# The end of the first expert layer: slot, table and pad steps placed among its last tiles

### What does this kernel compute?

```python
def _moe2_ref(x, expert_emb, tau, w1, w2):
    xn = x / (np.linalg.norm(x, axis=-1, keepdims=True) + 1e-06)
    en = expert_emb / (np.linalg.norm(expert_emb, axis=-1, keepdims=True) + 1e-06)
    logits = xn @ en.T / tau
    expert_idx = np.argmax(logits, axis=1)
    ...
    gate_w = probs[np.arange(N), expert_idx]
    for e in range(E):
        mask = expert_idx == e
        out[mask] = gate_w[mask, None] * (np.maximum(x[mask] @ w1[e], 0.0) @ w2[e])

def reference(**kwargs):
    ...
    x = attn_out.reshape(B * S, D)
    x = _moe_ref(x=x, **moe_kwargs)      # first expert layer, the same with x @ w_gate for logits
    return _moe2_ref(x=x, **moe2_kwargs) # second expert layer
```

### What does the change do?

- The last group's steps `own`, `slot` and `slot_int` follow `advance` at once in the body of tile 107; in all other groups they stay spread over the tile.
- The final table's steps stand between VectorE's pieces of tiles 107 and 108; the cast of the turned table to integers alone stays behind the last tile.
- SyncE writes all nine pads of this layer (ScalarE had four of them); the one behind all regions is issued first, as it needs no count.
- The full tiles are found from `kept`, a copy of the counts taken before the latest group is added, and their steps are spread over tiles 100 to 102 instead of 100 and 101; SyncE waits for the sends of one group less before it loads them.
- In the first layer's own table, made at the end of the attention, the same steps run in a row as before, but the pad behind all regions goes first.

`first + TURN * loops` is 100, so `unrolled` is 100 and `last_slots` is 107.

```diff
     k.taken = sb("taken", [P, E + 1])
+    k.kept = sb("kept", [P, E])
...
-    def vec_make(self, dve):
-        nc, k, st = self.nc, self.k, self.steps
...
-        def did(name, ins):
-            st.did(name, ins)
-            st.wait(dve, 0, name)
-
-        did("pads", nc.vector.tensor_copy(self.pads[:], nxt))
-        did("count", nc.vector.tensor_tensor(self.cnt[:], nxt, k.first_slot[:], ALU.subtract))
...
-        did("wexp", nc.vector.tensor_scalar(self.columns[:, 1:2], self.expert[:], float(E - 1),
-                                            float(EXP_SIZE[self.layer]), ALU.min, ALU.mult))
-        dve.wait_ge(self.in_rows, 1)
-        did("rows", nc.vector.tensor_copy(k.tiles[:, self.layer], self.turned.rearrange("p (w t) -> p w t", w=2)))
+        for name in names:
+            self.steps.wait_before(dve, 0, name)
+            if name == "pads":
+                ins = v.tensor_copy(self.pads[:], nxt)
+            elif name == "count":
+                ins = v.tensor_tensor(self.cnt[:], nxt, k.first_slot[:], ALU.subtract)
+            elif name == "up":
+                ins = v.tensor_scalar(self.up[:], self.cnt[:], float(TS - 1), None, ALU.add)
+            elif name == "int":
+                ins = v.tensor_copy(self.ints[:], self.up[:])
...
+            elif name == "wexp":
+                ins = v.tensor_scalar(self.columns[:, 1:2], self.expert[:], float(E - 1),
+                                      float(EXP_SIZE[self.layer]), ALU.min, ALU.mult)
+            else:
+                dve.wait_ge(self.in_rows, 1)
+                ins = v.tensor_copy(k.tiles[:, self.layer], self.turned.rearrange("p (w t) -> p w t", w=2))
+            self.steps.did(name, ins)
...
-    def fill(self, eng, region, experts, behind):
+    def fill_behind(self, eng, region):
+
+        eng.dma_start(region[E * CAP:ROWS, :].rearrange("(p i) c -> p i c", i=SS),
+                      self.k.empty[:]).then_inc(self.filled, 16)
+
+    def fill(self, eng, region, experts):
 
         self.steps.wait(eng, 0, "pads")
         for e in experts:
             at = eng.value_load(self.pads[0:1, e:e + 1], min_val=0, max_val=ROWS - TS)
             eng.dma_start(region[bass.ds(at, TS), :].rearrange("(p i) c -> p i c", i=SS),
-                          self.k.empty[:]).then_inc(self.filled, 16)
-        if behind:
-            eng.dma_start(region[E * CAP:ROWS, :].rearrange("(p i) c -> p i c", i=SS),
                           self.k.empty[:]).then_inc(self.filled, 16)
 
...
             if name == "count":
-                ins = v.tensor_tensor(self.cnt[:], k.next_slot[:, 1, :], k.first_slot[:], ALU.subtract)
+                ins = v.tensor_tensor(self.cnt[:], k.kept[:], k.first_slot[:], ALU.subtract)
...
-            table.fill(sp, k.region[0], range(0, E), True)
+            table.fill_behind(sp, k.region[0])
+            table.fill(sp, k.region[0], range(E))
...
-            table.vec_make(dve)
+            table.vec(dve, *table.STEPS)
...
-        self.slotting = Steps(sem("slotting"), ["ranks", "advance", "own", "slot", "slot_int"])
+        self.slotting = Steps(sem("slotting"), ["ranks", "kept", "advance", "own", "slot", "slot_int"])
...
+        elif name == "kept":
+            ins = nc.vector.tensor_copy(self.k.kept[:], nxt)
         elif name == "advance":
             ins = nc.vector.tensor_tensor(nxt, nxt, self.ranks_ps[:, GS * E:(GS + 1) * E], ALU.add)
...
-        sent_ahead = (first + TURN * loops + OFF) // GT - 3
+        unrolled = first + TURN * loops
+        sent_ahead = (unrolled + OFF) // GT - 4
+        last_slots = GT * (NG + 1) + 1 - OFF
...
-            table.fill(sp, k.region[1], range(0, E // 2), True)
+            table.fill_behind(sp, k.region[1])
+            table.fill(sp, k.region[1], range(E))
             table.wait_filled(sp)
...
             pipeline(act, body)
-            table.fill(act, k.region[1], range(E // 2, E), False)
...
-                making = isinstance(j, int) and j == first + TURN * loops
+                step = j - unrolled if isinstance(j, int) and j >= unrolled else None
+                end = j - last_slots if isinstance(j, int) and j >= last_slots else None
...
-                route((("unit",), (), ("logits", "scale")), (("hot",), ("ranks", "advance"), ()))
+                slots = ("ranks", "kept", "advance", "own", "slot", "slot_int")
+                now, later = (6, 6) if end == 0 else (3, 4)
+                route((("unit",), (), ("logits", "scale")), (("hot",), slots[:now], ()))
+                if end == 0:
+                    router.slotting.wait(dve, NG - 1, "advance")
+                    table.vec(dve, "pads")
                 if has(j, 0):
                     low_h(j, h, 0)
-                if making:
-                    full.vec(dve, "count", "int", "whole", "rows")
+                if step == 0:
+                    full.vec(dve, "count")
+                if step == 1:
+                    full.vec(dve, "weighted", "gone")
+                if end == 1:
+                    table.vec(dve, "steps", "ends")
                 if at == 2 and e is not None:
                     split.vec_low_piece(dve, e, cur, 3)
-                route((("away",), ("divisor", "floor"), ("best",)), (("exp_sum",), ("own",), ()))
+                route((("away",), ("divisor", "floor"), ("best",)), (("exp_sum",), slots[now:later], ()))
                 if has(j, 0):
                     low_h(j, h, 1)
-                if making:
-                    full.vec(dve, "ends", "passed", "expert")
+                if step == 0:
+                    full.vec(dve, "int", "whole")
+                if step == 1:
+                    full.vec(dve, "nth", "start", "weights", "early")
+                if end == 0:
+                    table.vec(dve, "count", "up")
+                if end == 1:
+                    table.vec(dve, "passed", "expert")
                 if has(j, -1):
                     low_x(j + 1, 1 - par)
                 if has(j, 0) and early(j):
                     note(j, h, turn)
                 if at == 1 and e is not None:
                     split.vec_low_piece(dve, e, cur, 0)
-                route((("real",), ("inverse", "power"), ("gaps",)), (("exp_eps",), ("slot",), ()))
+                route((("real",), ("inverse", "power"), ("gaps",)), (("exp_eps",), slots[later:later + 1], ()))
                 if has(j, 0):
                     low_h(j, h, 2)
-                if making:
-                    full.vec(dve, "weighted", "gone", "nth")
+                if step == 0:
+                    full.vec(dve, "rows", "ends")
+                if step == 2:
+                    full.vec(dve, "ahead", "upto")
+                if end == 0:
+                    table.vec(dve, "int", "shifted")
+                if end == 1:
+                    table.vec(dve, "gone", "nth")
                 if has(j, 1) and early(j - 1):
                     result(j - 1, 1 - par)
                 elif has(j, 1):
                     add(j - 1, 1 - par, cur if at else 1 - cur, (at - 1) % GT * SS)
                 if at == 1 and e is not None:
                     split.vec_low_piece(dve, e, cur, 1)
-                route((("unit_inv",), (), ("ranked",)), (("gate",), ("slot_int",), ()))
+                route((("unit_inv",), (), ("ranked",)), (("gate",), slots[later + 1:], ()))
                 if has(j, 0):
                     low_h(j, h, 3)
-                if making:
-                    full.vec(dve, "start", "weights", "early")
-                if isinstance(j, int) and j == first + TURN * loops + 1:
-                    full.vec(dve, "ahead", "upto", "from", "taken")
+                if step == 0:
+                    full.vec(dve, "passed", "expert")
+                if step == 2:
+                    full.vec(dve, "from", "taken")
+                if end == 0:
+                    table.vec(dve, "tiles", "left")
+                if end == 1:
+                    table.vec(dve, "offset", "start", "start_min", "wexp")
                 route(((), (), ("winner",)))
                 if at == 1 and e is not None:
                     split.vec_low_piece(dve, e, cur, 2)
@@ -2083,8 +2132,7 @@
             dve.wait_ge(hot_cleared, 7 + OFF)
             low_x(0, 0)
             pipeline(dve, body)
-            router.slotting.wait(dve, NG - 1)
-            table.vec_make(dve)
+            table.vec(dve, "rows")
```

More of the change, by code:

```diff
@@ L895, in __init__, with vec @@
         self.in_rows = ctx.enter_context(nc.semaphore(f"{name}_in_rows"))
-    def vec_make(self, dve):
-        nc, k, st = self.nc, self.k, self.steps
+    def vec(self, dve, *names):
+        nc, k, v = self.nc, self.k, self.nc.vector
         nxt = k.next_slot[:, self.layer, :]
-        def did(name, ins):
-            st.did(name, ins)
-            st.wait(dve, 0, name)
-        did("pads", nc.vector.tensor_copy(self.pads[:], nxt))
-        did("count", nc.vector.tensor_tensor(self.cnt[:], nxt, k.first_slot[:], ALU.subtract))
[L907 to L924, removed]
```

(35 more changed lines are left out.)

### What did one profiled run look like?

The page is one execution under the profiler, slowest core; times in us unless marked ns, Lnnn a source line. Parts: engine busy times, 40 slices in busy tenths (PEclk is TensorE's granted clock), DMA queues, the critical chain, the costliest instruction groups (busy, mean ns, idle before and its releaser), DMA issues. The chain is left out here.

```text
span 1859.4 us, 65000 instructions
## 1 busy us (share of the span) xinstructions
PE 1808.8 (97%) x18846; PEld 1629.1 (88%) x18847; DVE 1414.6 (76%) x3610; ACT 1247.8 (67%) x2907; POOL 795.4 (43%) x1120
## 2 busy tenths in 40 slices
PE   6899999999999999999999999999799999999998
PEld 5788888888888888889888888988699999999997
DVE  5789998889888537888888777777467777767676
ACT  1677777788887637777777777776355555555554
POOL 0033333367664523555455455544243333333333
PEclk9999999999999979999999999999899999999999
DMA  7022222233343221322322111111211111111110
GB/s 295 18 85 83 83 88 63 76 114 118 123 134 95 75 68 42 82 70 80 83 70 67 46 50 47 43 37 31 66 58 50 47 50 40 51 46 51 46 50 25
DMA packets 108829, 132.23 MB, mean 71 GB/s; under 512 B 16430, under 2 KB 86202, under 8 KB 108736
## 3 DMA queue, kind: packets, MB, share of 16 engines
q1 hardware_dynamic: 79232, 83.91, 16.2%
q0 software_dynamic: 19456, 38.20, 6.1%
q10 hardware_dynamic: 10048, 8.92, 1.7%
HBM read 90.41 MB, written 42.65 MB: 72 GB/s over the span
## 5 line engine op out<-in xcount | busy, mean ns | idle before, releaser
L1995 DVE SCALAR_TENSOR_TENSOR hT_l<-ps_hidden,hT_l 128x512 f16<-128x512 f32 x436 | 300.0, 688 | 126.9 <-ACT hT_l L1930 119.0
L2328 DVE SCALAR_TENSOR_TENSOR hT_l<-ps_hidden,hT_l 128x512 f16<-128x512 f32 x388 | 268.3, 691 | 161.4 <-ACT hT_l L2285 154.7
L2285 ACT ACTIVATE hT_l<-ps_hidden 128x512 f16<-128x512 f32 x388 | 231.6, 597 | 207.7 <-PE ps_hidden L2226 207.5
L1930 ACT ACTIVATE hT_l<-ps_hidden 128x512 f16<-128x512 f32 x436 | 260.2, 597 | 157.2 <-PE ps_hidden L1860 150.8
L1860 PE MATMUL ps_hidden<-xT_l,W 128*128 128x256 f16 x2616 | 358.1, 273 | 1.1 <-DVE xT_l L1990 1.1
L2367 POOL DMA_INDIRECT out<-out_rows_l,out_slots_l x194 | 188.4, 971 | 350.2 <-DVE out_rows_l L2336 311.5
L1875 PE MATMUL ps_y<-W,hT_l 128*128 x1744 | 323.9, 279 | 0.2 <-DVE hT_l L1995 0.2
L2226 PE MATMUL ps_hidden<-xT_l,W 128*128 128x256 f16 x2328 | 319.3, 274 | 1.0 <-DVE xT_l L2314 1.0
L1620 POOL DMA_INDIRECT rows<-grp_rows,grp_slots x210 | 210.0, 1000 | 184.3 <-ACT grp_rows L1564 59.3
L721 POOL DMA_INDIRECT rows<-att_rows,att_slots x192 | 189.7, 988 | 229.4 <-ACT exps L1264 90.3
L2240 PE MATMUL ps_y<-W,hT_l 128*128 x1552 | 276.6, 273 | 0.2 <-DVE hT_l L2328 0.2
(11 more groups left out here) (253 smaller groups left out, 2919.5 us busy)
## 6 DMA issues: line engine op xcount, KB each, us to landing
x_l<-rows SPq DMA_DIRECT2D x206, 130.0 KB, 2.1
w_chunk<-in_moe_w SPq DMA_DIRECT2D x34, 512.0 KB, 4.5
W<-in_kv SPq DMA_DIRECT2D x24, 512.0 KB, 13.0
q<-in_q SPq DMA_DIRECT2D x48, 256.0 KB
size_chunk<-in_moe_w SPq DMA_DIRECT2D x18, 512.0 KB, 4.0
w_chunk<-in_moe_w ACTq DMA_DIRECT2D x16, 512.0 KB, 3.9
rows<-grp_rows,grp_slots POOLq DMA_INDIRECT x210, 2.4
out<-out_rows_l,out_slots_l POOLq DMA_INDIRECT x194, 2.3
```

The source lines that it names most:

```text
L1930: nc.scalar.activation(hT[:, p, 0, :], psH[:, (HP * h + p) % HB, :], ACT.Relu).then_inc(h_high, 1)
L1995: nc.vector.scalar_tensor_tensor(out=hT[:, p, 1, :], in0=psH[:, (HP * h + p) % HB, :], scalar=0.0, in1=hT[:, p, 0, :], op0=ALU.max, op1=AL ...
L2285: nc.scalar.activation(hT[:, p, 0, :], psH[:, p, :], ACT.Relu).then_inc(h_high, 1)
L2328: nc.vector.scalar_tensor_tensor(out=hT[:, p, 1, :], in0=psH[:, p, :], scalar=0.0, in1=hT[:, p, 0, :], op0=ALU.max, op1=ALU.subtract).then ...
```

### What were the times without the change?

| | us |
|---|---|
| median of 3 runs (lowest, highest) | 1861.44 (1859.93, 1862.42) |
| the profiled execution, its own time | 1861.18 |
| the profiled execution, its span | 1859.4 |
| PE busy | 1808.8 (97%) |
| DVE busy | 1414.6 (76%) |
| ACT busy | 1247.8 (67%) |
| POOL busy | 795.4 (43%) |
| tiles 0 to 108 in the first expert layer, tiles 0 to 96 in the second | |

### What was expected?

TensorE was taken to bound the kernel, so its idle time counts. Hole 6.8, first full tile's load 1.3 and clock 1 sum to 9.1 us less: 1852.5 us, range 1849.3 to 1856.5.

### What happened to the run time?

Faster: a run takes 0.52% less time than it did.

The kernel after took 1850.78 us (median of 5 runs, 1849.88 to 1852.91), the kernel before 1861.44 us (5 runs, 1859.38 to 1862.42): 10.66 us less, a ratio of 0.9948 with the 95% interval 0.9935 to 0.9962. A second time, beside new runs of before, after took 1850.72 us (5 runs) and before 1858.05 us (8 runs): ratio 0.9961, interval 0.9947 to 0.9975. The first profiled execution of after took 1852.91 us and its span is 1851.2 us, 8.2 us less than the 1859.4 us of before.

The account below looks back on a forecast made before the run.

Parts of the forecast that it names:

- The hole: Between the two expert layers: pads written under the last two tiles let the next first load leave at about 1306, 6.8 us less.
- The load of the first full tile: At the first full tile: counts one group older let its load leave sooner, cutting TensorE's 1.58 us wait by 1.3 us.
- The clock: Start of the second layer's real work: a shorter hole may keep the clock high, about 2 us, one chance in two, so 1 us.
- Small steps before the last hidden piece: End of the first layer: two VectorE steps of about 0.2 us delay the last hidden piece by 0.3 to 0.4 us.
- The rival that these steps starve TensorE: Unrolled tiles: slot and early-tile steps ahead of VectorE's hidden pieces lose 1 us on six tiles, nothing won, 1867 us; slower: 0.02.

### Why was the prediction right, and which terms were off?

The predicted 1852.5 us (1849.3 to 1856.5) held 1850.78 us, and the forecast of faster was right. In what follows a turn is the transposition of rows that begins a tile, and the rank matmul is the one that counts a group's rows by expert. Main cause: in the kernel before, nine tiles of empty rows (the pads) were written only after the first expert layer's last tile, and their landing ended the layer. Now eight of them are written under the last two tiles and the ninth, which needs no count, 25 us sooner still. That and the table made between the tiles shorten the way from the last tile matmul of the layer to the next layer's first load from 10.38 to 3.00 us. Putting the pads alone back behind the last tile made it 10.58 us, and the kernel took 1857.39 us beside 1858.64 us of before on the same chip (ratio 0.9995, interval 0.9985 to 1.0005).

- *The hole, 6.8 us less: right.* The distance from the last matmul to the next layer's first turn went from 13.33 to 6.57 us, 6.76 less. The load left 7.38 us sooner, but took 3.57 us instead of 2.95 to the turn. Two misses of 0.6 us cancel here: the forecast had the load leave 3.6 us after the last matmul and be turned 2.95 us later, and it was 3.00 and 3.57 us. Where the first load took its more frequent 2.1 us the gain is 7.6 us: 12.70 us from last matmul to turn with the pads alone put back, 5.12 us in the second trace of after. The prediction told the gain as the work of the pads, with the table down to one cast. The runs show three limits one under the other for the way from the last matmul to the first load: with the pads alone put back it was 10.58 us, with the table's steps alone put back 8.05 us (the steps, and behind them TensorE's 16 small matmuls that close the layer, which ended 1.2 us after the table's cast), with the last group's slot steps alone spread over the tile again 4.32 us, with all three early 3.00 us. The latest of them sets the time, so the parts do not add up; the early pads without the table's steps between the tiles won 10.38 - 8.05 = 2.3 us of the 7.4.
- *The load of the first full tile, 1.3 us less: right in itself, wrong in the sum.* TensorE's wait for it fell from 1.58 to 0.31 us. What the prediction left out is what counts one group older cost: a copy of the counts in each of 35 groups, placed before the step that the next tile's turn waits for. It moved that step by 0.20 us and TensorE by 0.04 us a group, 1.3 us over the 33 groups up to the first full tile, as much as the load gave. Without the copy 18 groups took 307.92 us as before the change, with it 308.60 to 308.66 us in six traces; and from the layer's first turn to its last matmul the kernel without kept counts took 625.98 us, just as the kernel with them. The kept counts are worth nothing in this kernel.
- *A gain that was not seen.* Before, the steps that find the full tiles stood up to four at a time ahead of the next group's counts and held TensorE up for 0.59 us at one tile. Spread over three tiles they hold up none: from that group's rank matmul to the next turn it was 2.29 us before and 1.55 us with the spread and without the copy. This is behind the 0.54 us that the layer itself gained.
- *The clock, 1 us less on average: wrong in its way.* The step was that a shorter hole may keep the clock high. In after's first trace it did stay at 1.00 through the hole, then fell to 0.50 at the start of the real work, and the first to the third turn took 9.72 us, as before with 9.83. In the traces in which it was back at 1.00 by then this took 7.2 us. So the first trace of after gained 0.1 us from the clock, and its second, with 8.68 us, 1.15 us. The Trainium skill says on its page "TensorE: Matmul & The Clock Gate", in the part on the clock gate, that the array's clock drops to half after TensorE has been idle; the traces agree: before, it fell within 4.56 us in which TensorE had nothing to do, after, in the first trace, right behind 2.74 us of that. They also show that one long pause is not needed: in the second trace of after it fell at 1308.6, when TensorE had stood still for 1.22, 1.29 and 1.02 us with small pieces of work between, and had been at work again for 0.9 us. With 44 small matmuls in place of 24 in the last gap, at the start of the second layer, the clock stayed at 1.00 and the first to the third turn took 7.07 us; that is one trace, and the timed gain of 1.14 us (1849.58 against 1850.72) lies within overlapping intervals.
- *Small steps before the last hidden piece, 0.3 to 0.4 us: too high.* From the last group's rank matmul to the end of the last matmul it was 12.77 us before and 12.96 us after, 0.19 more. The rival that these steps starve TensorE for 1 us on each of six tiles while the start of the next block holds the layer's end (1867 us) did not come: that block began 0.7 us after the table's cast.

By the trace the sum is 8.2 us: 7.38 - 0.62 for the hole, 0.54 within the layer, 0.83 that had come about before the layer began, and 0.07 from the rest. So the change itself shows 7.4 us where the forecast had 9.1. The timed medians say 10.66 us the first time and 7.33 us the second, when before took 1858.05 us and after nearly the same 1850.72 us. That the first median lies so near the forecast is in part luck: the forecast's 1.3 us for the full tile came to nothing and its 1 us for the clock to 0.1, and no trace shows where the 2.5 us between 8.2 and 10.66 came from. In the only trace of before, the clock was low for 17 us and the second layer's first tiles ran at half rate; a kernel with a hole as long (the pads alone put back) ran them at full rate, in 7.23 us, in the one trace of it, taken on the chip where before took 1858.64 us. That before took less in the later timings for this reason is argued: there is no trace of before from them.

### What carries over to other kernels?

Before a change of stage, list all that ends the old one (here pads, table, last sends) with the time at which each could be done, as removing the last alone gives only the distance to the next: the early pads without the early table won 2.3 us of 7.4. Work that was put there only to keep an engine busy belongs on the list too: 16 small matmuls became the last thing to end once the pads were early and the table was late. A step added to a chain that TensorE waits for once a group is paid at every group: 0.04 us x 33 took back all of a one-time gain of 1.3 us. Such a copy would have to stand where nobody waits for it, which no run tried. When a hole is cut short, look at where the granted clock falls, since the low stretch may only move onto real work.

### What did the runs show of the hardware?

- The low stretch of the clock differs in place and length, by the shares of 0.50 and 1.00 in short stretches. In before it lasted from 1305.8 to 1322.9, in after's first trace from 1308.0 to 1314.8, in after's second from 1308.6 to 1312.0, and with the last group's slot steps spread from 1310.4 to 1313.8. With the pads alone or the table's steps alone put back behind the last tile it was over at 1314.6 and 1313.4, as the second layer's first tile was being turned, and the first to the third turn took 7.23 and 7.22 us.
- From issue to turn the first load of the new layer took 2.12 to 2.14 us in five traces (pads put back, table's steps put back, no kept counts, after's second, 44 small matmuls), but 3.57, 3.20 and 2.95 us in after's first, with the last group's slot steps spread, and in before. All are loads of 130 KB. The page "DMA: Bandwidth & Descriptors" of the Trainium skill gives, under the anatomy of one DMA, about 2.0 us of fixed cost whatever the size, measured on GpSimd's path; the 2.12 to 2.14 us here are on SyncE's queue, hold the transfer too, and lie near it; the 3.57 us show that more than this can come on top. What made three of the eight loads slower is open.
- SyncE issued the pads, each a DMA of 130 KB whose place it reads from the counts first, at 1.0 us each (4.01 us for four, 8.37 us for eight). The one pad at a fixed place took 0.42 to 0.43 us. So all nine behind each other took SyncE 8.8 us, and before, when ScalarE issued four of them at the same time, from 1304.50 to 1308.98, 4.5 us.
- A dependent step on VectorE with 8 numbers a partition takes 0.15 to 0.17 us in most cases and starts 0.20 us after the one before it; the table's sixteen steps took from 1304.05 to 1307.31 where they stood alone.
